# Expert slots with the second products three slots behind, and most tokens transposed by VectorE after an exchange through DRAM

## The chip, the core and the metric

The kernel runs on one core of a Trainium2 chip. The metric is the device time of one execution in microseconds; the time of a kernel is the median of its timed runs. A profile is one execution recorded by the hardware profiler. The engines are TensorE (PE; its weight loads are PEld), VectorE (DVE), ScalarE (ACT), GpSimd (POOL) and SyncE (SP), which here only issues DMAs.

## What is computed

Four batches of 576 tokens, width 512. Attention with 8 heads comes first, then a mixture of eight experts, then a gated layer with a convolution along the sequence. The change lies in the experts:

```python
logits = np.einsum('bsd,de->bse', x, w_gate)
...
        e = fresh_e            # the argmax, or the expert of the token before where the local gate says so
...
        h = np.maximum(x[b, s] @ w1[e], 0.0)      # 512 -> 1024
        out[b, s] = p[e] * (h @ w2[e])            # 1024 -> 512
```

## The kernel before

Three stages follow each other on the core: attention with routing (to about 220 us), the experts (220 to 523 us), the gated layer (to the end at 741 us). In the expert stage the tokens are sorted by expert into 25 slots of 128 rows (`SLOTS`; a slot has one expert, and the last slots are padding that is computed all the same). GpSimd gathers each slot's tokens from DRAM into `x_slots[:, s, :]`, all before 250 us. A slot then takes these steps:

- `turn_x` (L1304 to L1311): four PE transposes of 128x128 into `x_bank`. `move_x` (L1435) on VectorE splits that into a high and a low part, `xs_tr`.
- `hidden` (L1330 to L1347): 24 matmuls of 512 columns (4 blocks of width, 3 products of high and low parts, 2 halves) into `h_bank`. `relu` on VectorE writes `h_sb`, its columns ordered by quarters.
- the exchange `h_exchange` (L1224): SP writes `h_sb` to DRAM (`h_turn`, L1228) and reads it back in four DMAs (L1233) so that 32x32 blocks stand in their transposed places, in `h_swapped` (the space of `x_slots` 0 to 3). `h_turned` on VectorE then transposes inside the blocks into `ht_bank` (STREAM_TRANSPOSE, L1447), and `move_h_blocks` splits high and low into the one buffer `h_tr` (L1460, L1462). Slots 0, 1 and 24 are turned by PE instead (`turn_h`, L1383).
- `output` (L1349 to L1367): 24 matmuls of 512 columns into the one bank `y_bank`; `move_y` (L1502) copies it to `y_sb`, and SP stores that (`y_store`, L1239).

The order on every engine is written out by hand. PE runs hidden(s), turn_x(s+1), output(s-2). VectorE runs h_turned(s-2), move_h_blocks(s-2), move_y(s-3), relu(s), move_x(s+1). SP runs y_store(s), h_exchange(s+3), which is one queue: its wait for a landed write holds back all that stands behind it.

The weights of expert e use half e % 2 of `ring`. ScalarE issues the loads: `first_matrix` (w1) waits until the last hidden product of expert e-2 is done, `second_matrix` (w2) until its last output is done. Each load is 2 MB, then ScalarE writes two high parts (`high_parts`, L903) and GpSimd two low parts (`low_parts`, L913); `weights_of` on PE waits for both low parts. ScalarE's order for e = 2 to 7 is: load w1 of e+1, load w2 of e, high parts of w1, high parts of w2. With the inputs of this case the reference's routing makes the experts begin at slots 0, 3, 5, 8, 11, 14, 16 and 19.

## Time and profile before

| | us |
|---|---|
| median of 3 runs | 746.09 (745.82 to 746.37) |
| the profiled execution | 742.61 |
| its span in the trace | 740.8 |
| TensorE busy / VectorE busy / ScalarE busy / GpSimd busy | 718.6 / 462.8 / 321.4 / 328.2 |
| granted TensorE clock, mean | 0.995 |
| expert stage: first matmul of slot 0 to first transpose of the next stage | 220.29 to 523.34 |

The span is what the rows below are measured in; 1.8 us of the profiled execution lie around it, and the median of the timed runs is 5.3 us above it. "Idle before" of a row is the time in which its engine did nothing before it, with what ended that idle time.

### The profile page before, as it was taken

Reading aid. Unit: us, or ns where it says so; the run is one execution under the profiler, and the core shown is the slowest. Engines: PE = TensorE matmul, PEld = TensorE weight load, DVE = VectorE, ACT = ScalarE, POOL = GpSimd, SP = SyncE. Lnnn points to the kernel's source line nnn. Section 1 sums busy time; section 2 is a strip of 40 time slices with the busy share of each in tenths; the row PEclk is TensorE's granted clock in tenths of the full one; section 3 lists DMA queues with packets and bytes.
Section 4 is the critical chain, followed back from the end, with each engine's and each line's share of the span. In section 5 each row is a group of like instructions: output and inputs, shape, how many; then the busy total and the mean of one; then the engine's idle time right before and its main releaser. Section 6 shows DMA issues by size and latency. Waiting matters only on the chain.

```text
span 740.8 us, 14655 instructions
## 1 busy us (share of the span) xinstructions
PE 718.6 (97%) x4795; PEld 609.1 (82%) x4795; DVE 462.8 (62%) x1090; ACT 321.4 (43%) x634; POOL 328.2 (44%) x442
## 2 busy tenths in 40 slices
PE   7999999999989998999999999999999999999998
PEld 5888887888877876888787787887899989889986
DVE  5777878878776447666564665665399446536610
ACT  5777878878430023040312403200488335436610
POOL 7759788887337249081909718230421100000000
PEclk9999999999999999999999999999999999999999
DMA  8888889894076876677687777731521100000011
GB/s 171 197 230 212 224 224 226 216 232 121 17 216 184 260 247 218 212 246 253 199 281 256 245 242 226 228 128 44 142 65 30 46 33 15 29 30 15 29 42 58
DMA packets 115691, 116.49 MB, mean 157 GB/s; under 512 B 63884, under 2 KB 84644, under 8 KB 115620
## 3 DMA queue, kind: packets, MB, share of 16 engines
q1 hardware_dynamic: 95092, 69.59, 33.3%
q10 hardware_dynamic: 17056, 34.69, 13.8%
q0 software_dynamic: 3472, 11.28, 5.6%
q8 instruction: 43, 0.70, 0.4%
q14 instruction: 28, 0.23, 0.1%
HBM read 87.66 MB, written 27.86 MB: 156 GB/s over the span
## 4 chain that ended last, share of the span: by engine, by line
PE 64%; DMA 5%; DVE 2%; issue 2%; SPq 0%; POOL 0%; ACT 0%; POOLq 0%; DVEq 0%; ACTq 0%
PE row_bank L1360 17%; PE wide_bank L1343 16%; PE wide_bank L1655 14%; PE row_bank L1693 13%; DMA h_turn<-h_sb 2%; DMA x_slots<-h_turn 2%; PE bank L1309 1%; PE bank L1624 1%; DMA y_tok<-y_sorted,place_i 1%; DMA x_slots<-x_rows,token_of 0%; SPq L1233 0%; DMA y_sorted<-y_sb 0%; PE wide_bank L28 0%; PE bank L1644 0%; POOL y_tok L1597 0%
## 5 line engine op out<-in xcount | busy, mean ns | idle before, releaser
L913 POOL TENSOR_TENSOR ring<-raw_w,ring 128x2048 fp32r<-128x2048 f32 x28 | 128.3, 4607 | 110.8 <-ACT ring L903 110.8
L1360 PE MATMUL row_bank<-ring,h_tr 128*128 x600 | 144.7, 397 | 7.3 <-issue 4.0
L1343 PE MATMUL wide_bank<-ring,xs_tr 128*128 x600 | 142.8, 394 | 3.0 <-issue 2.3
L903 ACT ACTIVATE ring<-raw_w 128x2048 fp32r<-128x2048 f32 x30 | 55.8, 1908 | 203.1 <-DMA raw_w<-in_moe_w_dram 160.3
L1360 PEld LDWEIGHTS row_bank<-ring,h_tr 128*128 128x128 f32 x600 | 111.9, 190 | 31.6 <-issue 9.0
L1343 PEld LDWEIGHTS wide_bank<-ring,xs_tr 128*128 128x128 f32 x600 | 113.4, 190 | 27.3 <-issue 4.1
L1655 PE MATMUL wide_bank<-x_tr,ring 128*128 128x288 f32 x768 | 107.4, 297 | 0.0
L1655 PEld LDWEIGHTS wide_bank<-x_tr,ring 128*128 128x128 f32 x768 | 103.2, 188 | 1.1 <-issue 0.4
L1693 PE MATMUL row_bank<-ring,g_tr 128*128 128x512 f32 x432 | 100.2, 390 | 0.0
L1693 PEld LDWEIGHTS row_bank<-ring,g_tr 128*128 128x128 f32 x432 | 80.5, 188 | 16.1
L692 ACT ACTIVATE prob<-score,row_min 128x128 f32<-128x128 f32 (+2 forms) x144 | 83.4, 580 | 18.4 <-DVE row_min L555 15.4
L1745 DVE SCALAR_TENSOR_TENSOR conv<-h_pad,conv_col,conv 128x576 f32<-128x576 f32 x64 | 52.3, 817 | 53.9 <-ACT conv L1806 52.5
L251 POOL TENSOR_SCALAR bias<-ncum_row,cum_col 128x128 f32<-128x128 f32 (+3 forms) x128 | 66.9, 533 | 36.5 <-DVE row_min L555 30.4
L555 DVE CUSTOM_DVE_ANT_0 score<-score_ps,bias 128x128 f32<-128x128 f32 (+2 forms) x144 | 69.2, 513 | 19.1 <-issue 13.3
L1597 POOL DMA_INDIRECT y_tok<-y_sorted,place_i x20 | 19.9, 997 | 84.4 <-PE bank L1624 46.1
L1447 DVE STREAM_TRANSPOSE wide_bank<-x_slots 128x512 f32<-128x512 f32 x44 | 28.9, 703 | 43.6 <-DMA x_slots<-h_turn 43.4
L1474 DVE TENSOR_SCALAR h_sb<-wide_bank 128x512 f32<-128x512 f32 x48 | 32.3, 686 | 31.4 <-PE wide_bank L1343 20.9
L361 PE MATMUL turn_ps<-identity,prob 128*128 128x128 f32 x320 | 50.1, 279 | 1.3 <-ACT tail_tr L709 0.6
L1460 DVE CAST h_tr<-wide_bank 128x512 fp32r<-128x512 f32 x44 | 29.9, 681 | 26.7 <-PE row_bank L1360 26.7
L361 PEld LDWEIGHTS turn_ps<-identity,prob 128*128 128x128 f32 x320 | 36.2, 141 | 11.7 <-issue 5.0
L1797 ACT ACTIVATE h_pad<-wide_bank 128x576 f32<-128x576 f32 x32 | 20.9, 653 | 55.7 <-PE wide_bank L1655 55.4
L442 PEld LDWEIGHTS turn_ps<-prob_tr,v_nat 128*64 128x64 f32 x640 | 34.6, 137 | 12.2 <-issue 12.2
(242 smaller groups left out, 989.9 us busy)
## 6 DMA issues: line engine op xcount, KB each, us to landing
raw_w<-in_moe_w_dram ACTq DMA_DIRECT2D x12, 2048.0 KB, 11.5
h_turn<-h_sb SPq DMA_DIRECT2D x22, 512.0 KB, 3.2
x_slots<-h_turn SPq DMA_DIRECT2D x88, 128.0 KB, 3.0
ncum_row<-cum_rows SPq DMA_DIRECT2D x15, 512.0 KB, 5.7
y_sorted<-y_sb SPq DMA_DIRECT2D x26, 256.0 KB, 3.0
raw_w<-in_moe_w_dram SPq DMA_DIRECT2D x12, 512.0 KB, 4.0
ncum_tail<-cum_rows SPq DMA_DIRECT2D x32, 144.0 KB, 4.5
out_dram<-out_sb ACTq DMA_DIRECT2D x18, 256.0 KB, 2.0
```

Source lines behind the costliest of these rows:

```text
L251: return nc.gpsimd.tensor_scalar(out, row, col, 1.0, ALU.add, ALU.mult)
L361: last = nc.tensor.transpose(bank[:, at + j * P:at + (j + 1) * P], prob[unit(p, n) % 4][:, j * P:(j + 1) * P], identity[:, :])
L442: last = nc.tensor.matmul(bank[at, at_q:at_q + P], v_nat[p % 2][:, j, at], prob_tr[i][:, hh, j * P:(j + 1) * P], start=j == 0, stop=j == i)
L555: nc.vector.tensor_tensor_reduce(out=o, in0=a, in1=b, scale=1.0, scalar=3.0e38, op0=ALU.add, op1=ALU.min, accum_out=row_min[:, at % 4:at % ...
L692: nc.scalar.activation(prob[at % 4][:, 0:w], score[at % 3][:, 0:w], ACT.Exp, bias=row_min[:, at % 4:at % 4 + 1], scale=-1.0, accum_out=row ...
L903: nc.scalar.activation(high, whole, ACT.Copy).then_inc(high_ready, 1)
L913: nc.gpsimd.tensor_tensor(low, whole, high.bitcast(F32), ALU.subtract).then_inc(low_ready, 1)
L1343: last = nc.tensor.matmul(h_bank[:, half, :], xs_tr[:, a, kb, :], ring[:, bass.ds(n, 1), b, at:at + FH].rearrange("p a c -> p (a c)"), sta ...
L1360: last = nc.tensor.matmul(y_bank[:, :], h_tr[:, a, kb, :], ring[:, bass.ds(n, 1), 2 + b, kb * D:(kb + 1) * D].rearrange("p a c -> p (a c)" ...
L1655: last = nc.tensor.matmul(wide_bank[j % 2][:, half, 0:HALF], ring[:, 0, w, col:col + P], x2_tr[:, x, kb, at:at + HALF], start=kb == 0 and ...
L1693: last = nc.tensor.matmul(row_bank[outs % 2][:, :], g_tr[:, a, kb, lo:hi], ring[:, 0, 2 + w, kb * D:(kb + 1) * D], start=kb == 0 and (a, w ...
L1745: ins = V.scalar_tensor_tensor(c[:, :], h[:, k:k + S], conv_col[:, k * KF + f:k * KF + f + 1], c[:, :], ALU.mult, ALU.add)
```

## The change

- PE runs output three slots behind hidden (`BEHIND`) instead of two. For this `h_sb`, `h_tr`, `xs_tr` and the output bank get a second buffer each: `h_other` (the space of `x_slots` 4 and 5, from slot 5 on), `h_tr_other` (that of `x_slots` 6 to 9, from slot 9 on), `xs_other` (that of `last_at`) and `bank[1]`. PE turns h of slots 0 to 2 and 24.
- The tokens of slots 6 to 24 are turned as h is: SP writes `x_slots[:, s, :]` to DRAM (`x_turn`), reads it back in four DMAs with 512 contiguous bytes each row, and VectorE transposes blocks into `x_bank` (`turn_x_blocks`). These 19 slots have no PE transposes of x. The contraction order of the first product changes: block kb holds widths 4p + kb instead of 128 kb + p, so w1 is loaded with four whole rows (16 KB) for each partition, VectorE's transposes read `x_slots` with a stride of four elements, and so do PE's for slots 0 to 5.
- SP's exchange is split in a write and a read, with the x exchanges between them.
- ScalarE makes the high parts of w1 before it issues the load of the next w2.
- Small moves: semaphores that nobody waits for go, and the end of the stage runs output(21), output(22), output(23), turn_last.

```diff
-    def load_weights(eng, n, w, matrix):
-
-        eng.dma_start(raw[n][w][:, :].rearrange("p (c f) -> p c f", f=(F, D)[w]),
-                      matrix.rearrange("(c p) f -> p c f", p=P)).then_inc((w1_loaded, w2_loaded)[w][n], 16)
+    def load_weights(eng, n, w, matrix, whole_rows=False):
+
+        to = raw[n][w][:, :] if whole_rows else raw[n][w][:, :].rearrange("p (c f) -> p c f", f=(F, D)[w])
+        rows = matrix.rearrange("(p c) f -> p (c f)", p=P) if whole_rows else matrix.rearrange("(c p) f -> p c f", p=P)
+        eng.dma_start(to, rows).then_inc((w1_loaded, w2_loaded)[w][n], 16)
 
...
-    h_bank, ht_bank, x_bank, y_bank = wide_bank[0], wide_bank[1], bank[0], row_bank[0]
-    BY_PE = 2
+    h_bank, ht_bank, x_bank, y_banks = wide_bank[0], wide_bank[1], bank[0], (row_bank[0], bank[1])
+    BY_PE = 3
+    BEHIND = 3
+    X_BY_PE = 6
     h_swapped = [x_slots[:, 2 * n:2 * n + 2, :].rearrange("p s d -> p (s d)") for n in range(2)]
-    h_out, h_back, h_blocks, y_begun = sem("h_out"), sem("h_back"), sem("h_blocks"), sem("y_begun")
+    h_other = x_slots[:, 4:6, :].rearrange("p s d -> p (s d)")
+    H_OTHER = 5
+    h_tr_other = nc.alloc_sbuf_tensor_at("h_tr_other", [P, 2, KF, P], F32R, offset=address(x_slots) + 6 * 4 * D)
+    HT_OTHER = 9
+    x_out, x_back = sem("x_out"), [sem(f"x_back{n}") for n in range(2)]
+    h_out, h_back, h_blocks = sem("h_out"), [sem(f"h_back{n}") for n in range(2)], sem("h_blocks")
+
+    def h_of(s):
+        return h_other if s % 2 and s >= H_OTHER else h_sb[:, :]
+
+    def ht_of(s):
+        return h_tr_other if s % 2 and s >= HT_OTHER else h_tr
+
+    def outputs_until_free(s):
+        if s < HT_OTHER:
+            return s
+        return s - 1 if s != HT_OTHER else 0
...
+    xs_other = nc.alloc_sbuf_tensor_at("xs_other", [P, 2, KD, P], F32R, offset=address(last_at))
+    xs_both = (xs_tr, xs_other)
...
 
-        def h_exchange(s):
+        def h_write(s):
             n, i = s % 2, s - BY_PE
             sp.wait_ge(h_ready, 2 * s + 2)
-            above(sp, h_back, 16 * QUARTERS * i)
-            sp.dma_start(h_turn[n], h_sb[:, :]).then_inc(h_out, 16)
+            above(sp, h_back[n], 16 * QUARTERS * (i // 2))
+            sp.dma_start(h_turn[n], h_of(s)).then_inc(h_out, 16)
+
+        def h_read(s):
+            n, i = s % 2, s - BY_PE
             sp.wait_ge(h_out, 16 * (i + 1))
-            if i >= 2:
-                sp.wait_ge(h_blocks, 2 * i - 2)
+            above(sp, h_blocks, 2 * i - 2)
             for g in range(QUARTERS):
                 sp.dma_start(h_swapped[n][g * Q:(g + 1) * Q, :].rearrange("p (i c) -> p i c", i=QUARTERS),
                              h_turn[n][:, g * F // QUARTERS:(g + 1) * F // QUARTERS].rearrange("(i r) c -> r i c", r=Q))\
-                    .then_inc(h_back, 16)
+                    .then_inc(h_back[n], 16)
 
         def y_store(s):
             sp.wait_ge(y_ready, s + 1)
             sp.dma_start(y_sorted[s * P:(s + 1) * P, :], y_sb[:, :]).then_inc(y_stored, 16)
 
+        def x_write(s):
+            n, i = s % 2, s - X_BY_PE
+            sp.wait_ge(slot_loaded[s % GATHERS], 16 * (s // GATHERS + 1))
+            above(sp, x_back[n], 16 * QUARTERS * (i // 2))
+            sp.dma_start(x_turn[n], x_slots[:, s, :]).then_inc(x_out, 16)
+
+        def x_read(s):
+            n, i = s % 2, s - X_BY_PE
+            sp.wait_ge(x_out, 16 * (i + 1))
+            for g in range(QUARTERS):
+                sp.dma_start(x_slots[g * Q:(g + 1) * Q, s, :].rearrange("p (i c) -> p i c", i=QUARTERS),
+                             x_turn[n][:, g * P:(g + 1) * P].rearrange("(i r) c -> r i c", r=Q)).then_inc(x_back[n], 16)
+
         y_store(0)
-        h_exchange(2)
+        x_write(X_BY_PE)
         y_store(1)
-        h_exchange(3)
-        h_exchange(4)
-        for s in range(2, SLOTS - 1):
+        for s in range(BY_PE, SLOTS - 1):
+            if s == 5:
+                y_store(2)
+            elif s >= 7:
+                y_store(s - BEHIND - 1)
+            h_write(s)
+            if s + 3 < SLOTS:
+                x_read(s + 3)
+            h_read(s)
+            if s + 4 < SLOTS:
+                x_write(s + 4)
+        for s in range(SLOTS - 1 - BEHIND - 1, SLOTS - 1):
             y_store(s)
-            if s + 3 < SLOTS - 1:
-                h_exchange(s + 3)
 
         for t in range(TB):
             sp.wait_ge(gathered[t], 16)
...
         def first_matrix(e):
             act.wait_ge(h_done, 2 * slots_upto(e - 2))
-            load_weights(act, e % 2, 0, w1[e] if e < E else w_in)
+            load_weights(act, e % 2, 0, w1[e] if e < E else w_in, e < E)
...
         for e in range(2, E):
             first_matrix(e + 1)
+            high_parts(act, (e + 1) % 2, (e + 1) // 2, 0)
             second_matrix(e)
-            high_parts(act, (e + 1) % 2, (e + 1) // 2, 0)
             high_parts(act, e % 2, e // 2, 1)
         second_matrix(E)
...
-                                           x_slots[:, s, kb * P:(kb + 1) * P], identity[:, :])
+                                           every_fourth(s, kb), identity[:, :])
...
-            above(pe, y_ready, s)
+            above(pe, y_ready, s - 1)
...
+        turn_x(2)
         hidden(1, loaded=n)
-        turn_x(2)
         output(0)
         turn_h(1)
+        turn_x(3)
         hidden(2)
-        turn_x(3)
         output(1)
-        hidden(3)
-        turn_x(4)
-        for s in range(4, SLOTS - 1):
+        turn_h(2)
+        for s in range(BY_PE, SLOTS - 1):
+            if s + 1 < X_BY_PE:
+                turn_x(s + 1)
             hidden(s)
-            turn_x(s + 1)
-            output(s - 2)
-
+            if s == 4:
+                output(2)
+            elif s >= 6:
+                output(s - BEHIND)
         s = SLOTS - 1
         hidden(s, (0,))
+        output(s - 3)
         output(s - 2)
+        output(s - 1)
         turn_last()
-        output(s - 1)
         turn_h(s, (0,))
         hidden(s, (1,))
...
-            above(dve, h_done, 2 * s)
-            turned = x_bank[:, :].rearrange("p (k c) -> p k c", k=KD)
-            V.tensor_copy(xs_tr[:, 0, :, :], turned).then_inc(xs_high, 1)
+            above(dve, h_done, 2 * s - 2)
+            turned, to = x_bank[:, :].rearrange("p (k c) -> p k c", k=KD), xs_both[s % 2]
+            V.tensor_copy(to[:, 0, :, :], turned).then_inc(xs_high, 1)
             dve.wait_ge(xs_high, s + 1)
-            V.tensor_tensor(xs_tr[:, 1, :, :], turned, xs_tr[:, 0, :, :].bitcast(F32), ALU.subtract).then_inc(xs_ready, 1)
+            V.tensor_tensor(to[:, 1, :, :], turned, to[:, 0, :, :].bitcast(F32), ALU.subtract).then_inc(xs_ready, 1)
+
+        def turn_x_blocks(s):
+            n, i = s % 2, s - X_BY_PE
+            dve.wait_ge(x_back[n], 16 * QUARTERS * (i // 2 + 1))
+            dve.wait_ge(xs_ready, s)
+            V.transpose(x_bank[:, :].rearrange("p (k i r) -> p k i r", k=KD, i=QUARTERS),
+                        x_slots[:, s, :].rearrange("p (i c k) -> p k i c", i=QUARTERS, k=KD)).then_inc(xs_turned, 1)
...
+                V.tensor_tensor(to[:, 1, blocks, :], turned, to[:, 0, blocks, :].bitcast(F32), ALU.subtract).then_inc(ht_ready, 1)
 
         def relu(s, halves=range(2)):
             for half in halves:
                 dve.wait_ge(h_done, 2 * s + (1 + half))
-                if s > BY_PE:
-                    dve.wait_ge(h_out, 16 * (s - BY_PE))
-                else:
-                    above(dve, ht_turned, 2 * s + (half - 1))
+                if s > H_OTHER:
+                    dve.wait_ge(h_out, 16 * (s - 1 - BY_PE))
+                elif s == BY_PE + 1:
+                    dve.wait_ge(h_out, 16)
+                elif s <= BY_PE:
+                    dve.wait_ge(ht_turned, 2 * s if s == BY_PE else 2 * s + (half - 1))
                 to, of = h_sb[:, half * FH:(half + 1) * FH], h_bank[:, half, :]
                 if BY_PE <= s < SLOTS - 1:
-                    to, of = quarters_of_half(half), of.rearrange("p (k g c) -> p k g c", k=HK, g=QUARTERS)
+                    to, of = quarters_of_half(s, half), of.rearrange("p (k g c) -> p k g c", k=HK, g=QUARTERS)
                 V.tensor_scalar(to, of, 0.0, None, ALU.max).then_inc(h_ready, 1)
 
         def move_h(s, halves=range(2)):
...
         move_h(0)
         vector_weights(dve, then)
         dve.wait_ge(last_zeroed, 16)
-        for s in range(1, SLOTS - 1):
-            if s >= 4:
-                h_turned(s - 2)
-                move_h_blocks(s - 2)
-            if s == 3 or s > 4:
-                move_y(s - 3 if s > 4 else 1)
+        relu(1)
+        move_x(2)
+        move_y(0)
+        move_h(1)
+        relu(2)
+        move_x(3)
+        move_y(1)
+        move_h(2)
+        move_x(4)
+        relu(3)
+        move_x(5)
+        relu(4)
+        turn_x_blocks(6)
+        move_x(6)
+        move_y(2)
+        h_turned(3)
+        move_h_blocks(3)
+        relu(5)
+        turn_x_blocks(7)
+        move_x(7)
+        for s in range(6, SLOTS - 1):
+            if s > 6:
+                move_y(s - BEHIND - 1)
+                move_h_blocks(s - BEHIND)
             relu(s)
-            move_x(s + 1)
-            if s == 1:
-                move_y(0)
-                move_h(1)
-        h_turned(SLOTS - 3)
-        move_h_blocks(SLOTS - 3)
-        move_y(SLOTS - 4)
-        relu(SLOTS - 1, (0,))
+            h_turned(s - 2)
+            if s + 2 < SLOTS:
+                turn_x_blocks(s + 2)
+                move_x(s + 2)
+        s = SLOTS - 1
+        move_y(s - BEHIND - 1)
+        move_h_blocks(s - BEHIND)
+        relu(s, (0,))
         V.tensor_scalar(last_row[:, :], place_i[:, 0:TB], -1.0, float(LAST), ALU.mult, ALU.add).then_inc(last_placed, 1)
         dve.wait_ge(last_placed, 1)
         for t in range(TB):
             rows = slice(0, TAIL if t == TB - 1 else P)
             V.tensor_scalar(last_nat[rows, t, :], back[rows, :], last_row[rows, t:t + 1], weight[rows, t:t + 1], ALU.is_equal, ALU.mult)\
                 .then_inc(last_made, 1)
+        h_turned(SLOTS - 3)
+        move_h_blocks(SLOTS - 3)
+        move_y(SLOTS - 4)
         h_turned(SLOTS - 2)
-        move_h_blocks(SLOTS - 2, (0,))
+        move_h_blocks(SLOTS - 2)
         move_y(SLOTS - 3)
-        move_h_blocks(SLOTS - 2, (1,))
         move_y(SLOTS - 2)
         move_h(SLOTS - 1, (0,))
...
 
         pe.wait_ge(last_ready, 2)
+        pe.wait_ge(y_ready, SLOTS - 1)
```

## Rows read from the trace of the kernel before

**Rows 1.** The page: busy time by engine, the chain that ended last, one DMA issue.
```profile
PE 718.6 (97%) x4795; PEld 609.1 (82%) x4795; DVE 462.8 (62%) x1090; ACT 321.4 (43%) x634; POOL 328.2 (44%) x442
...
PE 64%; DMA 5%; DVE 2%; issue 2%; SPq 0%; POOL 0%; ACT 0%; POOLq 0%; DVEq 0%; ACTq 0%
...
x_slots<-h_turn SPq DMA_DIRECT2D x88, 128.0 KB, 3.0
```

**Rows 2.** Timeline of PE, undisturbed slots: start us, us, what, count, [idle before].
```profile
305.72 0.60 PE L1309 MATMUL bank<-identity,x_slots 128*128 128x128 f32 x4
306.08 5.74 PE L1360 MATMUL row_bank<-ring,h_tr 128*128 x24
311.65 5.60 PE L1343 MATMUL wide_bank<-ring,xs_tr 128*128 x24
317.09 0.60 PE L1309 MATMUL bank<-identity,x_slots 128*128 128x128 f32 x4
...
514.56 3.02 PE L1343 MATMUL wide_bank<-ring,xs_tr 128*128 x12
517.42 1.53 PE L1360 MATMUL row_bank<-ring,h_tr 128*128 x6
```

**Rows 3.** The same timeline, the stage's filling, its waits and its end.
```profile
229.63 5.76 PE L1343 MATMUL wide_bank<-ring,xs_tr 128*128 x24 [0.33 <-DVE xs_tr L1441]
...
241.13 1.03 PE L1383 MATMUL wide_bank<-identity,h_sb 128*128 128x128 f32 x8
241.92 5.70 PE L1343 MATMUL wide_bank<-ring,xs_tr 128*128 x24
...
282.03 7.06 PE L1360 MATMUL row_bank<-ring,h_tr 128*128 x24 [3.29 <-DVE y_sb L1502]
...
300.28 5.61 PE L1343 MATMUL wide_bank<-ring,xs_tr 128*128 x24
...
498.15 2.88 PE L1343 MATMUL wide_bank<-ring,xs_tr 128*128 x12
...
514.21 0.60 PE L1383 MATMUL wide_bank<-identity,h_sb 128*128 128x128 f32 x4
...
523.34 0.38 PE L1635 MATMUL bank<-identity,y_tok 128*128 128x128 f32 x2
```

**Rows 4.** VectorE's lines: busy us, mean ns | idle before, releaser.
```profile
L1447 DVE STREAM_TRANSPOSE wide_bank<-x_slots 128x512 f32<-128x512 f32 x44 | 28.9, 703 | 43.6 <-DMA x_slots<-h_turn 43.4
...
L1170 DVE TENSOR_REDUCE weight<-late 128x20 f32<-128x160 f32 x1 | 0.4, 446 | 0.0
...
L1166 DVE TENSOR_REDUCE late<-late 128x20 f32<-128x160 f32 x1 | 0.3, 307 | 0.0
```

**Rows 5.** Timeline of SyncE's queue around one weight load.
```profile
340.73 0.34 SPq L1228 DMA_DIRECT2D h_turn<-h_sb  x1
350.12 1.92 SPq L1233 DMA_DIRECT2D x_slots<-h_turn  x4
```

**Rows 6.** Windows: us, PE, PEld, DVE, ACT, POOL busy (x), PEclk, DMA share, GB/s.
```profile
466.00:476.00 10.00, 10.00 (x48) 8.27 (x47) 5.83 (x10) 0.04 (x1) 0.00 (x0) 1.00 0.93 311
...
300.00:500.00 200.00, 196.71 (x895) 161.81 (x895) 121.84 (x190) 40.95 (x22) 100.85 (x22) 1.00 0.70 230
```

**Rows 7.** Timeline of ScalarE, two weight loads in one go, then the last one.
```profile
266.98 6.28 ACTq L891 DMA_DIRECT2D raw_w<-in_moe_w_dram  x2
277.10 3.71 ACT L903 ACTIVATE ring<-raw_w 128x2048 fp32r<-128x2048 f32 x2 [13.88 <-DMA raw_w<-in_moe_w_dram]
...
464.25 0.38 ACTq L891 DMA_DIRECT2D raw_w<-in_moe_w_out_dram  x1
475.96 3.72 ACT L903 ACTIVATE ring<-raw_w 128x2048 fp32r<-128x2048 f32 x2 [18.66 <-DMA raw_w<-in_moe_w_out_dram]
```

**Rows 8.** Timeline of GpSimd, the last low parts, and the weight tile's landing times.
```profile
477.95 9.18 POOL L913 TENSOR_TENSOR ring<-raw_w,ring 128x2048 fp32r<-128x2048 f32 x2 [13.24 <-ACT ring L903]
...
DMA to landing us min/median/max: 9.9/11.5/18.4
```

More of the change, by code:

```diff
@@ L967, in sync_between @@
             rows = (D, F)[w] // 4
+            source = matrix[quarter * rows:(quarter + 1) * rows, :].rearrange("(c p) f -> p c f", p=P) if w else \
+                matrix.rearrange("(p c) f -> p c f", c=KD)[:, quarter:quarter + 1, :]
             sp.dma_start(raw[n][w][:, quarter * (WE // 4):(quarter + 1) * (WE // 4)].rearrange("p (c f) -> p c f", f=width),
-                         matrix[quarter * rows:(quarter + 1) * rows, :].rearrange("(c p) f -> p c f", p=P)).then_inc(first_loaded[part // 2], 16)
+                         source).then_inc(first_loaded[part // 2], 16)
     def sync_route(sp):
@@ L1296, in pool_experts, with every_fourth, quarters_of_half @@
         low_parts(pool, E, 1)
-    h_by_quarter = h_sb[:, :].rearrange("p (g k c) -> p g k c", g=QUARTERS, k=KF)
-    def quarters_of_half(half):
-        return h_by_quarter[:, :, half * HK:(half + 1) * HK, :].rearrange("p g k c -> p k g c")
+    def every_fourth(s, kb):
+        return x_slots[:, s, :].rearrange("p (c k) -> p k c", k=KD)[:, kb, :]
+    def quarters_of_half(s, half):
+        by_quarter = h_of(s).rearrange("p (g k c) -> p g k c", g=QUARTERS, k=KF)
+        return by_quarter[:, :, half * HK:(half + 1) * HK, :].rearrange("p g k c -> p k g c")
     def tensor_experts(pe):
@@ L1317, in turn_first_x @@
                 at = kb % 2 * P
-                last = nc.tensor.transpose(bank[kb // 2][:, at:at + P], x_slots[:, 0, kb * P:(kb + 1) * P], identity[:, :])
+                last = nc.tensor.transpose(bank[kb // 2][:, at:at + P], every_fourth(0, kb), identity[:, :])
                 if kb == 1:
@@ L1342, in hidden @@
                     for a, b in PARTS:
-                        last = nc.tensor.matmul(h_bank[:, half, :], xs_tr[:, a, kb, :],
+                        last = nc.tensor.matmul(h_bank[:, half, :], xs_both[s % 2][:, a, kb, :],
                                                 ring[:, bass.ds(n, 1), b, at:at + FH].rearrange("p a c -> p (a c)"),
@@ L1359, in output @@
                 for a, b in PARTS:
-                    last = nc.tensor.matmul(y_bank[:, :], h_tr[:, a, kb, :],
+                    last = nc.tensor.matmul(y_banks[s % 2][:, :], ht_of(s)[:, a, kb, :],
                                             ring[:, bass.ds(n, 1), 2 + b, kb * D:(kb + 1) * D].rearrange("p a c -> p (a c)"),
@@ L1363, in output @@
                                             stop=kb == KF - 1 and (a, b) == PARTS[-1])
-                if kb == HK - 1 and s == SLOTS - 3:
-                    last.then_inc(y_begun, 1)
             if KF - 1 in blocks:
@@ L1371, in turn_last @@
             pe.wait_ge(last_made, TB)
+            pe.wait_ge(xs_ready, SLOTS)
             for t in range(TB):
                 n = TAIL if t == TB - 1 else P
-                to = bank[1][:, 0:n] if t == TB - 1 else row_bank[1][:, t * P:t * P + n]
+                to = bank[0][:, 0:n] if t == TB - 1 else row_bank[1][:, t * P:t * P + n]
                 last = nc.tensor.transpose(to, last_nat[0:n, t, :], identity[0:n, 0:n])
@@ L1452, in move_h_blocks @@
             for half in halves:
-                if s == SLOTS - 2 and half == 0:
-                    dve.wait_ge(y_begun, 1)
-                else:
-                    dve.wait_ge(y_done, s)
-                blocks = slice(half * HK, (half + 1) * HK)
+                above(dve, y_done, outputs_until_free(s))
+                blocks, to = slice(half * HK, (half + 1) * HK), ht_of(s)
                 turned = ht_bank[:, half, :].rearrange("p (k c) -> p k c", k=HK)
                 dve.wait_ge(h_blocks, 2 * (s - BY_PE) + (1 + half))
-                V.tensor_copy(h_tr[:, 0, blocks, :], turned).then_inc(ht_high, 1)
+                V.tensor_copy(to[:, 0, blocks, :], turned).then_inc(ht_high, 1)
                 dve.wait_ge(ht_high, 2 * s + (1 + half))
-                V.tensor_tensor(h_tr[:, 1, blocks, :], turned, h_tr[:, 0, blocks, :].bitcast(F32), ALU.subtract).then_inc(ht_ready, 1)
+                V.tensor_tensor(to[:, 1, blocks, :], turned, to[:, 0, blocks, :].bitcast(F32), ALU.subtract).then_inc(ht_ready, 1)
         def relu(s, halves=range(2)):
@@ L1501, in move_y @@
             above(dve, y_stored, 16 * s)
-            V.tensor_copy(y_sb[:, :], y_bank[:, :]).then_inc(y_ready, 1)
+            V.tensor_copy(y_sb[:, :], y_banks[s % 2][:, :]).then_inc(y_ready, 1)
         move_first_x()
@@ L1865, in program @@
     h_turn = dram("h_turn", (2, P, F))
+    x_turn = dram("x_turn", (2, P, D))
     with ExitStack() as keep:
@@ L1875, in program @@
         att, mix = mixture(nc, always, keep, region, identity, attend, x_rows, y_sorted,
-                           w_gate, w_local, w1, w2, w_in, conv_w, w_out, out, h_turn)
+                           w_gate, w_local, w1, w2, w_in, conv_w, w_out, out, h_turn, x_turn)
         keep.callback(region.close)
```

15 lines of the change are left out of this document (7 added, 8 removed).

## Prediction

> **What bounds the kernel now.** I read the page's busy times and chain first. TensorE is busy 97% of the span and carries 64% of the chain, with 5% on DMAs and 2% each on VectorE and on issue [rows 1]. So time can come only out of TensorE's own work, or out of the few stretches in which TensorE waits. The change lies in the expert stage, so I then went through PE's timeline there. An undisturbed slot lasts 11.36 us: 5.44 from the start of hidden to the four x transposes, 0.36 until output begins (306.08 less 305.72), 5.57 for output until the next hidden [rows 2]. Where hidden goes straight to output, at 514.56, twelve matmuls take 2.86 instead of 2.72 (half of 5.44), so the switch alone costs 0.14 [rows 2]. Four transposes are therefore worth 0.36 less 0.14, 0.22 us a slot, and a slot without them should last 5.57 + 5.57 = 11.14 us.
>
> The stage also waits. From hidden(7) at 300.28 to hidden(24) at 498.15 are 17 slots of 11.64 us, so 17 x 0.28 = 4.8 us are waits [rows 3]. In the filling, output(3) began at 282.03 after 3.29 us of idleness, and its 24 matmuls then took 7.06 us where 5.74 is usual [rows 2, 3], the lower granted clock after the gap costing 1.3. The releaser named is the copy of y, but that stands on VectorE behind the transposed h, and VectorE lost 43.4 us in the stage waiting for the read of h to land, more than for anything else before its transposes [rows 4]. A row of SP shows why: an h write issued at 340.73, beside weight loads, was not followed by its read until 350.12 [rows 5], 9.4 us later. A two-slot lag doesn't cover write, read and split when a weight load is under way.
>
> **The change part by part: PE's work.** I lay PE's new order end to end. It starts from hidden(1), at 229.63 in both [rows 3].
> Until hidden(7) come six hidden, four output (0 to 3), four x transposes and two turned h. The two turned h cost 0.79 each (241.13 to 241.92) [rows 3]. 10 x 5.57 + 4 x 0.36 + 2 x 0.79 = 58.7, so hidden(7) starts at 288.35. Before it was at 300.28 with one output more done; on equal work (5.57) that is 6.4 us gained.
> Then 17 slots of 11.14 = 189.4 against 197.87: 8.5 gained, 3.7 of it transposes, 4.8 waits. Hidden(24) starts at 477.7.
> The end: half a hidden 2.86, three outputs 16.7, turn_last about 0.5 (five transposes at 0.36 for four), then as before from 514.21 to 523.34, 9.13 [rows 3]: 506.9. Total before clock and data problems: 523.34 - 506.9 = 16.4 us. The gated stage after it does not change and should move as a whole; its gather of y waits for output(23), which lies as far ahead of the end as before.
>
> **VectorE.** It is busy 121.84 of 200 us [rows 6], 7.1 a slot of 11.64, and gets one more transpose. The same instruction on contiguous input takes 703 ns [rows 4]. The new one reads with a stride of 16 bytes. The nearest row of a strided read is a reduction of 160 elements in 446 ns, against 307 contiguous [rows 4], 0.87 ns for each element, which for 512 elements would give 0.45 more. So 0.70 to 1.15 us; I take 1.15. Counted from the start T of hidden(s): its second half ends at T + 5.4, then relu 0.7, h transposes 1.3, x transpose 1.15, x split 1.4: T + 10.0. It next waits for an output that ends at T + 11.1, and the h split that follows has its first half ready 2.1 later, where PE wants it 5.6 later. So VectorE has over 1 us of idleness and 3.5 us of lead: the addition costs nothing; without that lead it would be about 1 us a slot.
> The Trainium skill ("SBUF — State Buffer", "Door 1: The DMA port swizzle") says that SBUF has 16-byte lines, at full speed only with at least two hits a line, which speaks against both new reads. The two reductions agree in direction. By it VectorE's sum still stays under the slot, and the total would not change.
> PE's transposes of slots 0 to 5 read with the same stride. No row shows PE doing this. Between nothing and their doubling (0.36 for each of six, 2.2) I take 0.5, near nothing because their weight loads run under other matmuls.
>
> **Exchanges.** SP gets five DMAs more a slot, and its order is y store, h write, x read, h read, x write. Queued behind a wait for a landed h write are the h read, the next x write and the next y store. The median of such a landing is 3.0 us [rows 1]; with two waits of that and the issues the queue is idle for a third of a slot. Beside a weight load (9.4) [rows 5] the write of T + 6.2 has landed at T + 15.6, the y store goes at T + 18 and must have landed by T + 22.3, when VectorE overwrites `y_sb`; it does with 1 us to spare. h has almost two slots from write to use, x at least one. I cost the exchanges at nothing. Uncovered they would cost as now, about 0.3 us a slot.
> Bytes: 230 GB/s over 11.64 us are 2.7 MB a slot, x adds 0.52, and 3.2 MB in 11.14 us are 287 GB/s. At a share of 0.93 the engines moved 311 GB/s and at 0.70 they moved 230, 334 and 329 for a full share [rows 6]. That is 86%: enough, with longer landings.
> The Trainium skill ("DMA: Bandwidth & Descriptors", "Specifications") gives a limit of about 358 GB/s for the core's share of HBM; by that the use would be 80%.
>
> **Weights.** This is where gain can go. Before, w1 and w2 are issued together. Now ScalarE must see w1 land and make its high parts (3.72) [rows 7] before it issues w2, and in-order it then waits for that one as well. Call the two landings S. A w1 load took 10.1, with w2 queued behind; the only single load of the second kind 11.7 [rows 7]; the extremes are 9.9 and, behind another load, 18.4 [rows 8]. The low parts need 1.9 + 9.2 = 11.1 after landing [rows 7, 8]. Low end of S: 9.9 + 11.7 = 21.6, less if whole rows load faster (no row shows it). High end: 23.4, twice 11.7, plus 0.52 MB of x traffic twice at 334 GB/s, 3.1: 26.5. I take 23.5, near the single load.
> Tightest are experts 5 and 6 (slot 14 and 15 are one expert). Hidden(13) ends at 360.8; w1 of 6, w2 of 5, w1 of 7 and w2 of 6 follow with three high parts between: w2 of expert 6 is whole at 360.8 + 2S + 11.2 + 11.1 = 383.1 + 2S. Output(16) wants it at 288.35 + 12 x 11.14 + 5.57 = 427.6. PE waits 2S - 44.5, so 2.5 us at 23.5 and nothing below 22.2. Over the whole row of six experts w2 of expert 7 is whole at 266.0 + 6S + 11 x 3.72 + 11.1 = 318 + 6S, against output(19) at 461: no wait below 23.8, but six times the excess above.
>
> **Sum.** -16.4 + 2.5 + 0.5 = -13.4 in the span: 740.8 becomes 727.4, the profiled execution 729.2, the median 746.09 - 13.4 = 732.7.
>
> **The rivals.** (a) S is 24.5 to 26.4, as the bytes would have it. The wait grows to 6S - 143, 4 to 15 us, and the time is 734 to 745; about 739 in the middle. For it: 86% of the DMA engines. Against it: ScalarE's loads are now one at a time, no longer two in one go.
> (b) SP's queue: a second landing of 9.4 in the same slot lets the y store land 6 us later, the copy of y is 5 late, and after the 3.5 of lead output loses 1.8. At half of 12 loads that is 11: 741.
> (c) The transposes don't give what they should: if a switch of products costs 0.36 without them, 19 x 0.22 = 4.2 come back: 737. Against it speaks the switch at 514.56.
> (d) Slower than before: the weight chain of (a) with S above 26.5, where it eats all of 16.4. At 27.5, that is 13.8 a load, 22 us of waiting: 752. For it: one landing of 18.4 [rows 8]; against it: that one was queued behind another, and the single load in these rows took 11.7 [rows 7].
>
> **How the numbers follow.** Forecast as summed, from 728 to 736 (S from 21 to 24.2): 0.60. (a) 0.16, (b) 0.10, (c) 0.08, (d) 0.06. The range for 8 in 10 goes from 728 (no wait, fast whole rows) to 741, past (c) and the lower half of (a). Faster by over 0.2% (about what a measurement can tell from no change, 1.5 us): 0.90, the upper end of (a) and a bad (b) giving 0.04 to no change, (d) 0.06.
>
> **What would show it.** PE's timeline after: slots of 11.14 without x transposes, hidden(7) near 288, the first transpose of the gated layer near 510, no waits but one of some us before output(16). ScalarE's rows: w1 landings near 10.5, w2 near 12.5. VectorE's x transposes at 0.7 to 1.15. Wrong if slots show waits released by x_slots reads (b), if waits stand at each change of expert (a, d), or if slots stay at 11.36 (c). A mistake in the hand-laid filling, where x of slots 6 and 7 comes by exchange at once, would show as waits before 288.

## The result: slower, where faster was forecast

| | before | after |
|---|---|---|
| median of 6 runs, us | 743.63 (739.72 to 746.37) | 756.32 (750.93 to 764.17) |
| profiled execution / its span, us | 742.61 / 740.8 | 757.26 / 755.5 |
| VectorE busy, us | 462.8 | 481.7 |
| granted TensorE clock, mean | 0.995 | 0.98 |

The three runs that stood ahead of the prediction are among the six of before. The ratio to before is 1.0152 (1.0098 to 1.0205): the change costs 1.5%, 11 us. One of the six runs of after (764.17 us) was in a slower state, at a lower clock than the others, and is left out of the ratio. The forecast was 732.7. The spans divide like this, in us (a second "product" is an output):

| stretch | before | forecast | after |
|---|---|---|---|
| start of hidden(7), with one output more done before the change | 300.28 | 288.35 | 287.18 |
| from there to hidden(24), 17 slots | 197.87 | 189.4 + 2.5 of waits | 222.38 |
| from there to the first transpose of the gated layer, with one output more after the change | 25.19 | 29.2 | 29.31 |
| the gated layer | 217.5 | 217.5 | 216.6 |

Everything went as laid out except the seventeen slots. The page of after, its chain of the work that ended last and four of its DMA issues, which answer to [rows 1]:

```profile
PE 718.3 (95%) x4727; PEld 608.3 (81%) x4727; DVE 481.7 (64%) x1107; ACT 321.9 (43%) x634; POOL 328.6 (43%) x442
...
PE 48%; DMA 17%; SPq 4%; DVE 3%; issue 2%; ACT 0%; DVEq 0%; POOLq 0%; ACTq 0%
...
x_slots<-h_turn SPq DMA_DIRECT2D x84, 128.0 KB, 3.0
...
y_sorted<-y_sb SPq DMA_DIRECT2D x26, 256.0 KB, 4.0
...
h_turn<-h_sb SPq DMA_DIRECT2D x11, 512.0 KB, 6.5
h_turn<-x_slots SPq DMA_DIRECT2D x10, 512.0 KB, 9.5
```

TensorE's busy time hardly moved. DMAs, 5% of the chain before, are now 17%, with SyncE's issuing at 4%. The page gives the same chain by line, and so which DMAs they are: stores of y 5%, writes of h (`h_turn`, from both its buffers) 7%, writes of x 4%.

```profile
PE wide_bank L1730 14%; PE row_bank L1769 13%; PE wide_bank L1390 8%; PE bank L1407 6%; DMA y_sorted<-y_sb 5%; PE row_bank L1407 4%; DMA x_turn<-x_slots 4%; DMA h_turn<-x_slots 4%; DMA h_turn<-h_sb 3%; SPq L1258 3%; SPq L1276 1%; PE bank L1699 1%; DMA x_slots<-x_turn 1%; DMA x_slots<-x_rows,token_of 0%; PE wide_bank L1429 0%
```

PE's timeline of after (start us, us, what, count, idle before and its releaser), beside [rows 2, 3]:

```profile
297.04 3.30 PE L1407 MATMUL row_bank<-ring,h_tr 128*128 x9 [4.25 <-DVE h_tr L1515]
...
304.20 5.60 PE L1390 MATMUL wide_bank<-ring,xs_tr 128*128 x24
320.87 7.84 PE L1407 MATMUL bank<-ring,h_tr 128*128 x24 [11.07 <-DVE h_tr L1515]
328.55 5.60 PE L1390 MATMUL wide_bank<-ring,xs_other 128*128 x24
333.99 5.60 PE L1407 MATMUL row_bank<-ring,h_tr 128*128 x24
339.43 5.60 PE L1390 MATMUL wide_bank<-ring,xs_tr 128*128 x24
...
370.21 7.12 PE L1407 MATMUL bank<-ring,h_tr_other 128*128 x24 [3.41 <-DVE h_tr_other L1515]
...
409.24 8.03 PE L1407 MATMUL row_bank<-ring,h_tr 128*128 x24 [4.72 <-DVE h_tr L1515]
...
458.09 7.33 PE L1407 MATMUL row_bank<-ring,h_tr 128*128 x24 [2.61 <-DVE h_tr L1515]
```

An undisturbed slot lasts 10.88 us (328.55 to 339.43), better than the forecast 11.14. But six times output finds its h not split. From start to start these six gaps, less 5.44 for the hidden in front of each, are 4.4, 11.2, 3.6, 4.9, 2.8 and 0.6: 27.5 us. After the first five the next 24 matmuls take 7.0 to 7.9 us instead of 5.44, 9.6 us in all. The granted clock was 0.68 to 0.77 in the windows of those matmuls and 1.00 behind the sixth gap. In two windows of after (us, busy times, granted clock, DMA share, GB/s) it was 0.56 right after the long gap, nearly all at 1.2 GHz, and 1.00, all at 2.4 GHz, later:

```profile
321.00:326.00 5.00, 5.00 (x13) 3.94 (x14) 4.93 (x8) 0.00 (x0) 5.00 (x2) 0.56 0.94 310
345.00:350.00 5.00, 5.00 (x24) 4.14 (x23) 4.25 (x6) 0.00 (x0) 0.00 (x0) 1.00 0.78 254
```

Together 17 x 10.88 + 27.5 + 9.6 = 222.1, the measured 222.4.

**The longest gap, read backwards.** The timeline of VectorE, ScalarE's issues and SyncE's queue in after:

```profile
292.82 0.34 ACTq L893 DMA_DIRECT2D raw_w<-in_moe_w_dram  x1
293.20 0.38 SPq L1270 DMA_DIRECT2D x_turn<-x_slots  x1
293.68 0.38 SPq L1251 DMA_DIRECT2D h_turn<-h_sb  x1
302.64 2.94 SPq L1276 DMA_DIRECT2D x_slots<-x_turn  x4
304.40 0.39 ACTq L893 DMA_DIRECT2D raw_w<-in_moe_w_dram  x1
305.67 2.30 SPq L1258 DMA_DIRECT2D x_slots<-h_turn  x4
308.07 0.65 SPq L1270 DMA_DIRECT2D x_turn<-x_slots  x1
308.76 0.43 SPq L1264 DMA_DIRECT2D y_sorted<-y_sb  x1
309.30 0.38 SPq L1251 DMA_DIRECT2D h_turn<-x_slots  x1
312.51 1.10 DVE L1496 STREAM_TRANSPOSE bank<-x_slots 128x512 f32<-128x512 f32 x1 [10.37 <-DMA x_slots<-x_turn]
317.89 1.74 SPq L1276 DMA_DIRECT2D x_slots<-x_turn  x4
318.59 0.69 DVE L1557 COPY y_sb<-row_bank 128x512 f32<-128x512 f32 x1 [3.52 <-DMA y_sorted<-y_sb]
```

ScalarE starts a weight load at 292.82. SyncE's x write at 293.20 lands only at 302.6, and SyncE stands still for it, since its next instruction is the read of that x. The x read goes at 302.64, meets the second load of 304.40 and lands at 312.5; VectorE has waited 10.37 us for it. Behind all this in the queue stands the store of y(3), ready at 295.5: it goes at 308.76, 13 us late, and lands at 318.6 beside the second load. Only then may VectorE overwrite `y_sb`, and the split of h stands behind that copy: output(5) starts at 320.87. The chain view of after, which follows each step back to what released it, shows the waits that ended last there (start us, us, what). They are three landings one behind the other, the first being h of slot 5 at 280.98; the x read is not among them:

```profile
280.98 10.37 DMA h_turn<-x_slots
...
293.20 9.42 DMA x_turn<-x_slots
...
308.76 9.74 DMA y_sorted<-y_sb
...
320.87 4.20 PE bank L1407 x9
```

The third gap, at 370.21, has an h write of 9.2 us (345.79) and a y store of 9.2 (358.61) in this chain, and no x write. Over the stage VectorE waits 35.8 us for stored y and 19.1 for x, where before it waited for h [rows 4]:

```profile
DVE y_sb L1557 <- DMA y_sorted<-y_sb: 35.8, 8, 8.9
...
DVE bank L1496 <- DMA x_slots<-x_turn: 19.1, 4, 10.4
```

(line waited for: us in total, times, longest). SyncE itself waited 80.4 us for landed x writes and 26.5 for landed h writes:

```profile
SPq L1276 <- DMA x_turn<-x_slots: 80.4, 14, 9.5
...
SPq L1258 <- DMA h_turn<-h_sb: 17.5, 6, 6.3
...
SPq L1258 <- DMA h_turn<-x_slots: 9.0, 5, 6.4
```

### The profile page after: what moved, and what is told of

Read it like the earlier page. It is cut to its first block, busy times and chain, and to the rows that moved or that the text cites. A ratio compares the mean times of both kernels' runs of the same rounds, so it can differ in the third digit from the quotient of the medians.

```text
span 755.5 us, 14636 instructions
## 1 busy us (share of the span) xinstructions
PE 718.3 (95%) x4727; PEld 608.3 (81%) x4727; DVE 481.7 (64%) x1107; ACT 321.9 (43%) x634; POOL 328.6 (43%) x442
## 4 chain that ended last, share of the span: by engine, by line
PE 48%; DMA 17%; SPq 4%; DVE 3%; issue 2%; ACT 0%; DVEq 0%; POOLq 0%; ACTq 0%
PE wide_bank L1730 14%; PE row_bank L1769 13%; PE wide_bank L1390 8%; PE bank L1407 6%; DMA y_sorted<-y_sb 5%; PE row_bank L1407 4%; DMA x_turn<-x_slots 4%; DMA h_turn<-x_slots 4%; DMA h_turn<-h_sb 3%; SPq L1258 3%; SPq L1276 1%; PE bank L1699 1%; DMA x_slots<-x_turn 1%; DMA x_slots<-x_rows,token_of 0%; PE wide_bank L1429 0%
## 5 line engine op out<-in xcount | busy, mean ns | idle before, releaser
L1769 PEld LDWEIGHTS row_bank<-ring,g_tr 128*128 128x128 f32 x432 | 80.4, 188 | 16.2
L1407 PE MATMUL row_bank<-ring,h_tr 128*128 x312 | 79.1, 412 | 11.7 <-DVE h_tr L1515 11.6
L1407 PEld LDWEIGHTS row_bank<-ring,h_tr 128*128 128x128 f32 x312 | 62.2, 201 | 26.7 <-issue 13.3
L1390 PE MATMUL wide_bank<-ring,xs_tr 128*128 x312 | 73.9, 391 | 0.4 <-DVE xs_tr L1482 0.4
L1390 PEld LDWEIGHTS wide_bank<-ring,xs_tr 128*128 128x128 f32 x312 | 58.2, 188 | 12.8 <-issue 1.0
L1390 PE MATMUL wide_bank<-ring,xs_other 128*128 x288 | 67.5, 390 | 0.0
L1390 PEld LDWEIGHTS wide_bank<-ring,xs_other 128*128 128x128 f32 x288 | 53.9, 188 | 11.1
L1407 PE MATMUL bank<-ring,h_tr_other 128*128 x192 | 46.6, 400 | 3.9 <-DVE h_tr_other L1515 3.9
L1407 PEld LDWEIGHTS bank<-ring,h_tr_other 128*128 128x128 f32 x192 | 36.8, 193 | 12.7 <-issue 5.1
L361 PEld LDWEIGHTS turn_ps<-identity,prob 128*128 128x128 f32 x320 | 36.4, 141 | 11.8 <-issue 5.0
L321 PE MATMUL score_ps<-k_tr,q_tr 64*128 64x128 f32 (+3 forms) x256 | 45.1, 470 | 0.1
```

Source lines behind the costliest of these rows:

```text
L321: nc.tensor.matmul(out[:, hh, 0:(i + 1) * P], q_tr[u][at, i * P:(i + 1) * P], k_tr[u][at, 0:(i + 1) * P], start=True, stop=True).then_inc( ...
L361: last = nc.tensor.transpose(bank[:, at + j * P:at + (j + 1) * P], prob[unit(p, n) % 4][:, j * P:(j + 1) * P], identity[:, :])
L1390: last = nc.tensor.matmul(h_bank[:, half, :], xs_both[s % 2][:, a, kb, :], ring[:, bass.ds(n, 1), b, at:at + FH].rearrange("p a c -> p (a ...
L1407: last = nc.tensor.matmul(y_banks[s % 2][:, :], ht_of(s)[:, a, kb, :], ring[:, bass.ds(n, 1), 2 + b, kb * D:(kb + 1) * D].rearrange("p a c ...
L1769: last = nc.tensor.matmul(row_bank[outs % 2][:, :], g_tr[:, a, kb, lo:hi], ring[:, 0, 2 + w, kb * D:(kb + 1) * D], start=kb == 0 and (a, w ...
```

## The experiments

Three theories. Q: what stands behind a wait in SyncE's in-order queue is late, and the single `y_sb` hands that to VectorE and PE. B: the bytes of the x exchange fill the DMA engines. W: ScalarE's new order or w1's 16 KB rows hold the other DMAs up. All ratios are to the kernel before on the same chip, with 95% intervals; "idle" is the sum of PE's idle times in front of products from output(4) or hidden(6) to hidden(24), in the one profiled execution. For after it is 26.5 us.

**No exchange of x** (a_bype).

```diff
-    X_BY_PE = 6
+    X_BY_PE = SLOTS
             hidden(s)
+            if s >= 4 and s + 2 < SLOTS:
+                turn_x(s + 2)
```
(and x_write, x_read and turn_x_blocks gone)

> The changed kernel without the exchange of x: PE turns the tokens of all slots, as before the change, with four transposes after hidden(s); second products stay three slots behind, with all second buffers, ScalarE's new order and w1 in whole rows. Theory Q (SyncE's queue: its waits for landed x writes beside weight loads hold back the x reads, h reads and y stores, and the waits of PE follow) and theory B (the bytes of the x exchange fill the DMA engines) both say that the 37 us lost between hidden(7) and hidden(24) go nearly all, and that 19 times 0.36 us of transposes come back: about 725 us. Theory W (ScalarE's new order or the whole rows of w1 delay the other DMAs) says that most of the loss stays: 745 us or more.

Measured: 742.38 us, 0.9992 (0.9956 to 1.0028), idle 8.9. Both Q and B had promised 725. The exchange of x accounts for the loss against before, but 12 us that the third slot of lag should have brought were still missing. VectorE now waited even longer for y:

```profile
DVE y_sb L1554 <- DMA y_sorted<-y_sb: 42.4, 6, 9.3
```

and SyncE 122 us for landed h writes (26.5 in after): with the x waits gone it stood at the next wait instead. W had named 745 or more, so it falls as the cause of the loss against before, though this kernel still has w1's whole rows and ScalarE's new order, and a part of the missing 12 us could be theirs. Q had named the wrong wait as the one that matters.

**x writes two slots earlier** (a_early): eight places in DRAM, `x_write(s + 6)` for `x_write(s + 4)`, a semaphore for each write in flight.

> The changed kernel with each x write issued two slots earlier, into one of eight places in DRAM instead of two, so that SyncE finds it landed when it comes to the read. The same DMAs and bytes. Theory Q: the 80 us in which SyncE waits for landed x writes shrink to under 20, the waits of PE to under 10 us in all, and the time falls to 725 to 735 us. Theory B: the bytes are the same, so the time stays within 5 us of the changed kernel, 750 us or more.

Measured: 754.48 us, 1.0159 (1.0072 to 1.0246), idle 27.4. No gain at all, as B said. But its trace shows why Q's number was wrong too: the waits for x writes went, those for h writes rose from 26.5 to 96.2 us, and VectorE's wait for stored y from 35.8 to 46.5. Removing one wait from the queue let it fall into the next, ahead of the same y store.

```profile
SPq L1258 <- DMA h_turn<-x_slots: 49.6, 9, 8.2
SPq L1258 <- DMA h_turn<-h_sb: 46.6, 11, 9.7
```

**A second y buffer** (a_ytwo).

```diff
+    def y_of(s):
+        return late[:, :] if s % 2 else y_sb[:, :]
-            above(dve, y_stored, 16 * s)
+            above(dve, y_stored[s % 2], 16 * (s // 2))
```

> The changed kernel with a second buffer for y (the space of the routing's late tile), so that VectorE's copy of y waits for the store of two slots before instead of the last one. SyncE's queue is as it was. Theory Q in the form that the y store at the end of the queue is the link to PE: VectorE's 35.8 us of waiting for stored y go, and the time falls by 15 to 30 us, to 726 to 740. If the late x reads hold VectorE by themselves, the waits move to the x transposes and the time falls by less than 10 us.

Measured: 744.84 us, 1.0031 (1.0000 to 1.0063), idle 14.8. All of VectorE's wait for y goes, and with it most of the loss (1.52% to 0.31%) at equal bytes; VectorE then waits 43.4 us for x reads. The time misses the 726 to 740 expected, since the waits moved in part to the x transposes. It is the first run that shows the link from the y store to PE.

**Both edits** (a_both).

> Both edits together: x writes two slots earlier and a second y buffer. Theory Q: nearly no waits of PE after hidden(7), slots of 10.88 us, the expert stage about 37 us shorter than in the changed kernel: 718 to 724 us, clearly below the kernel before. Theory B: within 8 us of the changed kernel.

Measured: 741.42 us, 0.9995 (0.9966 to 1.0024), idle 12.2. As fast as before, not the 718 to 724 expected. VectorE still waits 33.0 us for x reads and 12.5 for h reads: SyncE waits 89.8 us for landed h writes, with the next reads behind it. One of PE's waits here ends with a part of the weights, 3.65 us in front of output(4).

**The h read one slot later in the queue**, first without the exchange of x (b_bype: a_bype with both y buffers).

```diff
-            h_write(s)
-            h_read(s)
+            if s > BY_PE:
+                h_read(s - 1)
+            h_write(s)
```

> The changed kernel without the exchange of x (PE turns all tokens), with the second y buffer, and with SyncE reading h of slot s - 1 back in slot s, so that it never waits in its queue for a landing just issued. Theory Q, in the form that waits for landings inside SyncE's queue make the stalls: none of PE's waits stays between hidden(7) and hidden(24), slots last about 11.2 us with their transposes, and the time is 727 to 733 us. Theory B (bytes): the x exchange is gone, so this one is also fast; told apart by its difference to the kernel with the exchange.

Measured: 731.17 us, 0.9854 (0.9807 to 0.9901), idle 0. No wait of PE over 0.3 us is left from hidden(1) on. From a_bype this is 1.4%, for two edits, not told apart here, that change no byte and no matmul. SyncE still waits 70 us for landings, but now the y store goes ahead of that wait.

With the exchange of x and early writes (b_lag):

> The changed kernel with x writes two slots earlier, the second y buffer, and h of slot s - 1 read back in slot s: SyncE's waits for landings go from over 100 us to under 10. Same DMAs and bytes as in the changed kernel. Theory Q: waits of PE under 5 us after hidden(7), 720 to 727 us. Theory B: the x reads still land late beside weight loads (VectorE waited 33 us for them in the kernel before this edit), waits of PE stay at 8 us or more plus the clock, 732 us or more.

Measured: 737.85 us, 0.9914 (0.9877 to 0.9951), idle 14.7 in an execution 2 us above the median. Against a_both that is 0.8%, at the same bytes (the h write also went behind the x read here). It is in the range that B had named, 732 or more, not in Q's 720 to 727. My expectation that SyncE's waits go under 10 us failed: they are 94 us. Only what stands behind them changed.

**x read five slots ahead** (b_ahead), and the same with **ScalarE's old order** (b_order).

> As the kernel before it in this call, with x read back two slots earlier still (five slots ahead of its use by PE). VectorE's waits for x reads go to nearly nothing. Theories Q and B both allow it the best time, 718 to 724 us; if it is not under 727, something else than when the transfers are issued holds it, and bytes or VectorE's own time are left.

> The last kernel with ScalarE's old order: the load of w2 is issued before the high parts of w1 are made. If ScalarE's new order matters to the weights (my prediction said that it makes loads serial), this differs by 3 us or more; the traces so far show w2 issued 0.6 us after the first high part begins, so I expect within 3 us of the kernel with the new order.

Measured: 733.15 us, 0.9853 (0.9783 to 0.9924), and 730.93 us, 0.9828 (0.9777 to 0.9879); idle 12.0 and 8.7. VectorE's waits for x reads are gone, but not its waits for h reads, 28.6 us in b_ahead, and neither kernel is under the 727 expected. The two orders can't be told apart. About half of the idleness is now at hidden(6) (5.2 and 4.8 us), after the first h write stood behind fourteen DMAs of x at the filling, of b_ahead:

```profile
282.40 8.54 PE L1403 MATMUL wide_bank<-ring,xs_tr 128*128 x24 [5.24 <-DVE x_slots L1542]
```

**The bytes alone** (c_ballast): b_bype, whose PE never waits, plus write and read-back of tokens that have been used already, which nobody but SyncE waits for.

```diff
             h_write(s)
+            if s >= 10:
+                x_read(s)
+            if 10 <= s + 1 < SLOTS - 1:
+                x_write(s + 1)
```

> The kernel whose tokens are all turned by PE, with two y buffers and the h read one slot later in SyncE's queue (b_bype, 731 us, no wait of PE in the stage), plus the DMAs of the x exchange as ballast: for slots 10 to 23 the tokens, already used, are written to DRAM and read back, and nobody but SyncE waits for them. Theory B (the bytes of the exchange, beside weight loads, delay h and y): waits of PE come back, 5 us or more, and the time rises by over 4 us to 735 or more. Theory Q (only the place of the waits in the queue matters): this ballast has again its write's wait in SyncE's queue, so it says the same at the waits' places, but one of at most 10 us a slot that h and y can bear; under 3 us more. Told apart by the landing times of h and y in the trace: longer in all DMAs under B, the same under Q.

Measured: 730.81 us, 0.9848 (0.9801 to 0.9895), idle 0. In this order of the queue the bytes cost nothing, against B. They are there, as one window shows (columns as in [rows 6]), of c_ballast:

```profile
311.00:480.00 169.00, 169.00 (x771) 140.59 (x770) 104.69 (x163) 37.20 (x20) 92.80 (x22) 1.00 0.89 283
```

and the same window of b_bype:

```profile
311.00:480.00 169.00, 169.00 (x771) 140.68 (x770) 104.67 (x163) 37.21 (x20) 94.13 (x22) 1.00 0.73 241
```

Landings do get longer (median from 300 to 480 us, of all DMAs of h, mostly reads, 3.1 to 4.2 us, of y 5.5 to 7.0). That was the sign expected under B, but a queue in the right order bears it. In after the share was 0.79, less than here. The ballast starts only at 321.8 us, when the two first gaps of after, the longest among them, are over; c_fill, the next run, has the whole exchange. What neither run separates is how much the longer landings add in after's own order, since a_bype took away bytes and waits together.

**SyncE's queue by need** (c_fill): b_order with the first two x reads ahead of the second y store, and h read, y store and h write ahead of the x DMAs in each slot.

> The kernel with the exchange of x five slots ahead, two y buffers, the h read one slot later and ScalarE's old order (b_order, 731 us), with SyncE's queue ordered by need: the first two x reads before the second y store, and in each slot the h read, the y store and the h write ahead of the x read and x write. b_order lost 4.8 us at hidden(6) plus 2.9 of lower clock because the first h write stood behind ten x DMAs. Theory Q: that wait goes, 722 to 727 us, below b_bype by the four transposes of 19 slots. Theory B: the waits move elsewhere, 729 us or more.

Measured: 728.49 us, 0.9806 (0.9758 to 0.9855). This keeps the whole change, exchange of x included, and is 13.4 us faster than before on its chip. It lies between Q's 722 to 727 and B's 729 or more, and its step from b_order is inside the intervals. Its bytes are those of after, whose ratio is 1.0152, so B falls as a cause by itself. One wait is left, still at hidden(6) and as long as ever, so that part of the expectation was wrong: VectorE waits 4.1 us for the first h write and 5.4 for an h read there, which is 10.2 us in landing. From there on PE never stops:

```profile
282.03 8.10 PE L1403 MATMUL wide_bank<-ring,xs_tr 128*128 x24 [5.01 <-DVE x_slots L1542]
...
328.05 5.60 PE L1403 MATMUL wide_bank<-ring,xs_tr 128*128 x24
333.49 5.60 PE L1420 MATMUL bank<-ring,h_tr 128*128 x24
338.93 5.60 PE L1403 MATMUL wide_bank<-ring,xs_other 128*128 x24
...
480.37 2.88 PE L1403 MATMUL wide_bank<-ring,xs_tr 128*128 x12
```

**The old contraction order and small w1 pieces** (c_plain: b_bype with these), and with ScalarE's old order as well (c_plain_order).

> b_bype (all tokens turned by PE) with the contraction order of the kernel before: w1 loaded in pieces of 4 KB instead of whole rows of 16 KB, tokens read by PE without stride. If the 16 KB rows crowd out SyncE's DMAs (theory W), h and y land earlier here and the time falls; if they help, w1 lands 1 to 2 us later, as in the kernel before, at no cost. Without the stride the four transposes should cost 0.36 instead of 0.40 us in 22 slots, 0.9 us. I expect within 2 us of b_bype.

> c_plain with ScalarE's old order. What is left of the change here is the third slot of lag with its buffers, plus the second y buffer and the later h read. Within 2 us of c_plain; all theories say that the weights are no bound, so the two loads in one go only lengthen landings.

Measured: 730.19 us, 0.9841 (0.9794 to 0.9887), and 730.04 us, 0.9835 (0.9790 to 0.9881). Neither moves the time, so W costs nothing in this order. But b_bype's PE has no wait that a shorter landing could end sooner, and the landings did change: SyncE waits 36.5 us for landed h writes in c_plain against 70 in b_bype, and the longest of them takes 9.1 us against 11.3. That w1's whole rows cost something in the order of after is therefore not excluded; small pieces were not tried there. Against it as the main cause speaks that an h write took 9.4 us beside a load in small pieces too [rows 5].

So nearly the whole gain is to be had without any exchange of x: the third slot, two y buffers and the moved h read give 11.8 us on this chip, the exchange on top 1.5 more, inside the intervals. How much of the 11.8 needs the third slot isn't shown, since the kernel before, two slots behind, was not run with the second y buffer and the moved h read.

## Why the prediction was wrong

**What bounds it, and PE's work: right.** The stage is bound by PE and its waits. Hidden(7) came 1.2 us earlier than laid out and the end within 0.1. The undisturbed slot was too pessimistic, 10.88 and not 11.14. I had taken 0.14 for each switch of products from the one at 514.56, but four transposes stand right in front of that one too (514.21) [rows 3]; after shows 5.44 for every undisturbed product, so the 0.13 went with the transposes. c_fill's hidden(24) at 480.37 stands beside the forecast 477.7.

**VectorE: right.** The strided block transpose takes 1.08 us (range given 0.70 to 1.15, taken 1.15) against 0.70 for the contiguous one. It hardly lies on the path: the chain of after holds it once in the stage (278.17, 1.14 us), that of c_fill not at all:

```profile
L1503 DVE STREAM_TRANSPOSE wide_bank<-x_slots 128x512 f32<-128x512 f32 x42 | 27.5, 700 | 6.5 <-DMA x_slots<-h_turn 6.5
L1496 DVE STREAM_TRANSPOSE bank<-x_slots 128x512 f32<-128x512 f32 x19 | 20.4, 1076 | 19.1 <-DMA x_slots<-x_turn 19.1
```

The rule of the Trainium skill on 16-byte lines ("SBUF — State Buffer", "Door 1: The DMA port swizzle") agrees in direction with these two rows. PE's strided transposes cost 0.39 for four instead of 0.36, 0.2 in all where I had put in 0.5.

**Exchanges: here it failed.** "I cost the exchanges at nothing" rested on one landing of 9.4 a slot beside a load and 3 for all others, and so found 1 us to spare for the y store. The 3.0 of [rows 1] is moreover the landing of the reads of h. The writes had a median of 3.1 in before and have 9.2 in after (from 255 to 500 us, longest 11.9), those of x 7.1 and the stores of y 7.5. Two weight loads follow each other and cover 24 us (292.82 to 316.85), and in one queue an h write of 10.4, an x write of 9.4 and a y store of 9.7 stood one behind the other, with an x read of 9.9 beside the last. From the issue of the x write to the next h write (293.20 to 309.30) it is 9.4 for the landing and 6.7 for the issues, 16 us for a slot of 11. The wait for the x write, which the change puts ahead of all the rest, I had counted at the median of 3 and not at 9.4; it is 80 us of SyncE's time. But it isn't the one wait that matters: without it (a_early) SyncE stood at the h writes and nothing was gained. Measured waits of PE: 27.5 us, plus 9.6 of lower clock that I had counted for before and not for after.

**Rival (b)** named this mechanism and this place, the y store and the copy behind it. It was priced at 11 us, as 1.8 for each of six loads; measured is 37 in six gaps. It let one more landing take 9.4 and gave the y store itself 3. Its 741 also left out the 2.5 us of weight waits that the sum has, with which it is about 743.5. It had a chance of 0.10 and should have been the case that ends slower.

**Weights: wrong, harmlessly.** I let each load wait for the high parts of the one before. In after the load of w2 goes 0.6 us after the first high part has begun:

```profile
276.92 1.92 ACT L904 ACTIVATE ring<-raw_w 128x2048 fp32r<-128x2048 f32 x1 [14.67 <-DMA raw_w<-in_moe_w_dram]
277.48 0.39 ACTq L893 DMA_DIRECT2D raw_w<-in_moe_w_dram  x1
```

The two landings of expert pairs summed to 21.8 to 24.0 us (9.4 + 12.4 up to 11.6 + 12.4), 23.5 being taken; no wait of PE in the seventeen slots of after ends with a weight part. Rivals (a), (c) and (d) did not happen: the kernel is slower, as in (d), but not by the weights.

**The bytes: right, and the wrong question.** I forecast a share of 0.86; c_fill runs at 0.88 and 283 GB/s without a wait over 169 us. The limit of about 358 GB/s that the Trainium skill gives ("DMA: Bandwidth & Descriptors", "Specifications") is exceeded over 10 us, so here the measurement decides. The windows are of before, then of c_fill:

```profile
310.00:320.00 10.00, 10.00 (x47) 8.29 (x47) 5.91 (x9) 3.72 (x2) 2.12 (x1) 1.00 1.01 382
370.00:380.00 10.00, 10.00 (x46) 8.29 (x45) 7.31 (x11) 3.72 (x2) 2.36 (x1) 1.00 1.01 367
```

What stays open: why an h or x write of 0.25 to 0.5 MB beside one 2 MB load takes about as long as that load, and why the median landing of an h write is near 8 us (8.0 to 8.5) in a_bype, b_bype and c_plain too, which have no exchange of x. Splitting the loads was not tried.

## What to carry to other kernels

For each in-order queue write down its instructions in order with each wait's longest seen landing, not the median, and add them up against the period; a DMA that reads back what the same queue has just written belongs a slot later, behind everything that is ready (0.8% from a_both to b_lag). Removing one wait of such a queue can gain nothing (a_early), since the next one takes its place. A single buffer between a store and an engine on the critical path ties that engine to the queue; here a second one was worth 1.2%.

## What was not expected of the hardware

- Four PE transposes between two products cost a slot 0.49 us, not the 0.36 between their first start and the next product: the product behind an output also starts 0.13 earlier without them (11.37 us before, 10.88 in after and c_fill).
- ScalarE issues a DMA while its own activation is running: at 277.48 during the one of 276.92 to 278.84.
- Whole rows of 16 KB did not load w1 clearly faster than pieces of 4 KB: in after from 8.9 to 11.6 us, but in b_bype and c_plain, which differ in this and in the stride of PE's reads, 9.3 to 11.6 and 9.9 to 11.8.
- The length of a gap alone doesn't tell what the clock does after it: behind 1.8 us of PE's idleness in a_bype (at 411.12) the granted clock of the next 7 us was 0.76, behind 2.7 us in a_both (at 322.32) that of the next 6 us was 1.00.
